# Attention and experts in one part, with the first slot of rows ahead of the last batch's routing

## The chip, the cores and the metric

The kernel runs on one core of one Trainium2 chip. The metric is the device time of one execution in microseconds, the median over several executions. Times inside a profile are microseconds from the start of the span.

## What is computed

Attention with a threshold (4 batches, 8 heads, 576 positions, head size 64), then a layer of 8 experts with one expert per row (2304 rows of 512), then a dense layer with softplus (512 to 2048 to 512).

```python
scores = scale * np.matmul(q, k.transpose(0, 1, 3, 2))
scores = np.where(scores >= scores.max(-1) - tau, scores, -1e9)      # per row
attn   = softmax(scores);  x = (attn @ v), heads side by side         # [2304, 512]
logits = normalized(x) @ normalized(expert_emb).T / moe_tau           # [2304, 8]
e      = argmax(logits);   gate = softmax(logits)[e]
x      = gate * (relu(x @ w1[e]) @ w2[e])                             # 512 -> 1024 -> 512
out    = softplus(x @ w_in) @ w_out
```

## The kernel before, in words

It consists of three functions, each with its own set of PSUM tensors: `attention`, `experts` and `last_layer`. Each one opens a block with one program per engine (SyncE, TensorE, ScalarE, VectorE, GpSimd). A block ends on every engine only when all five programs of it have ended, and the next one starts from there. Inside a block, order between engines comes from semaphores that are written out by hand; each engine goes through its own program in order.

`attention` goes over 32 heads in a software pipeline of steps. When the eight heads of a batch b are done, VectorE picks each row's expert (`choose_a`, `choose_b`), TensorE counts rows by a product with a triangular matrix (`rank`, L410), VectorE makes the row's place out of it (`places`, L654), and GpSimd scatters the batch's rows of x to a DRAM tensor `rows_in` (`scatter`, L828, five indirect DMAs of up to 128 rows), where each expert has its own region of 2304 + 128 rows. For batches 0 to 2 this lies inside the pipeline. For the last batch it stands behind it, followed by `tables` (L667) on VectorE, which works out for each of 25 slots of 128 rows which expert it belongs to and where its rows start. An expert's last slot is filled up with rows of zeros: SyncE waits for the counts (L308), reads each expert's end from SBUF into a register and writes 128 rows of zeros behind it (L311, eight DMAs of 256 KB, each from a tile of 256 columns that is read twice), and waits for all of them. TensorE runs 26 warm-up products behind the last rank (L445).

`experts` goes over the 25 slots. Per slot: `x_T` transposes the rows (L1068), ScalarE (`x_hi`) and VectorE (`x_lo`) split them into a high and a low half, `up` does the first layer (L1087 to L1089, 24 products of 512 columns), ScalarE and VectorE do the relu of one half each, `h_T` transposes (L1096), both engines split again, and `down_` does the second layer (L1111 to L1113, 24 products). The order on TensorE is up(s), x_T(s+1), down_(s-1), h_T(s). SyncE loads the rows of slot s+2 once x_T(s) is done (L966) and stores what a slot gives (L970). At its start TensorE runs nine warm-up products and x_T(0), up(0), while ScalarE first takes the sums of squares of the last batch's five chunks and VectorE the gates of all rows (`gates`); x_hi(0) and x_lo(0) stand behind these.

The weights come through GpSimd: for each expert two loads of 2 MB from DRAM into `raw` (L1001), two DMA copies of 2 MB from `raw` into `ring` (`cast`, L1022), and two subtractions in four pieces that give the low halves (`split`, L1009). The ring holds two experts, so expert j's cast waits for the second layer of expert j-2's last slot. Expert 0's weights and the first `raw` half of expert 1 are there from the attention; at L1025 GpSimd waits for the last scatter and the last sum of squares, since the other half of `raw` holds x until then. Plain DMAs of GpSimd run on the queue q0 (software_dynamic), those of SyncE on q1 (hardware_dynamic).

Of the kernel before, what the change touches and what calls it, by code (L numbers as in the profile page):

```python
# [4 lines left out]
F32 = mybir.dt.float32  # L5
# [70 lines left out]
class Routing:  # L76


    def __init__(self, nc, sem, ar):
# [8 lines left out]
        self.ends = ar("ends", [1, 8], I32)  # L88
        self.s_x = sem("s_x")
# [9 lines left out]
def attention(nc, sem, pb, areas, ident, XF, XR, raw, ring, first, rt, emb_sb, qT, kT, v, tau, emb, moe_tau, w1, w2, xs_dram):  # L99

    ar, ar2 = areas
    OW = D + E
# [16 lines left out]
    square = ar("square", [P, DM], F32)  # L119
    IE = ar("IE", [P, H, 2, OW], F32)  # L120
    LP = [ar(f"LP{i}", [P, CH, H, E], F32) for i in range(2)]
# [32 lines left out]
    past, pastw = (t[0:1, 0:SLOTS * E].rearrange("o (s e) -> o s e", e=E) for t in (q_in[0], k_in[0]))  # L154
# [7 lines left out]
    pre = ar2("pre", [P, E + 1, E], F32)  # L162
    lower = ar2("lower", [P, E + 1, E], F32)
# [5 lines left out]
    rank_ps = t_ps[:, BANK - (CH + 1) * E:BANK]  # L169

# [57 lines left out]
    s_x, s_sq, s_lr, s_scat = rt.s_x, rt.s_sq, rt.s_lr, rt.s_scat  # L228

# [35 lines left out]
    with block:  # L265
        @block.sync
        def _(sp):
# [23 lines left out]
            def step(i):  # L291
# [8 lines left out]
                if i == 2:  # L300
                    sp.wait_ge(s_con, CONSTS)
                    sp.dma_start(xs_dram[E * CAP:E * CAP + (E - 1) * P, :].rearrange("(p s) (h d) -> p (s h) d", p=P, h=2),
                                 zeros[:, :].unsqueeze(1).to_broadcast([P, 2 * (E - 1), DM // 2])).then_inc(s_zero, 16)

            next_q_k(-2)
            stages(step)

            sp.wait_ge(s_tail, 1)  # L308
            for e in range(E):
                at = sp.value_load(tail_row[0:1, e:e + 1], min_val=0, max_val=E * CAP - P)  # L310
                sp.dma_start(xs_dram[bass.ds(at, P), :].rearrange("p (h d) -> p h d", h=2),  # L311
                             zeros[:, :].unsqueeze(1).to_broadcast([P, 2, DM // 2])).then_inc(s_zero, 16)
            sp.wait_ge(s_zero, 16 * (E + 1))

        @block.tensor
        def _(pe):
# [122 lines left out]

            pe.wait_ge(s_pad, 1)  # L440
# [3 lines left out]
            pe.wait_ge(rt.s_w[0], 1)  # L444
            warm_up(nc, sc_ps[0][:, 0:BANK], unit(0), 26)  # L445

        @block.scalar
        def _(act):
# [92 lines left out]
            act.preload_act_table_set("exp_and_others")  # L541
            stages(step)

        @block.vector
        def _(dve):
# [108 lines left out]
            def places(b, turned):  # L654
# [10 lines left out]
                nc.vector.tensor_copy(rt.place[:, b, :], plf[:, :]).then_inc(s_place, 1)  # L665

# [41 lines left out]

            stages(step)
# [4 lines left out]
            tables()  # L714

        @block.gpsimd
        def _(pool):
# [110 lines left out]
            def scatter(b, chunks):  # L828
                pool.wait_ge(s_place, b + 1)
                pool.wait_ge(s_x, X_OPS * H * (b + 1))  # L830
                for c in chunks:
# [46 lines left out]
            stages(step)  # L878
            scatter(B - 1, range(CH))


def sum_squares(nc, act, rt, XF, XR, square, b, c):
    n = CH * b + c
    act.wait_ge(rt.s_x, 2 * H * (b + 1))
    if n:
        act.wait_ge(rt.s_sq, n)
    rows = P if c < FULL else REM
    src = XF[:, b % 2, c, :] if c < FULL else XR[0:REM, b % 2, :]
    nc.scalar.activation(square[0:rows, :], src, ACT.Square,
                         accum_out=rt.ss[0:rows, b, c:c + 1]).then_inc(rt.s_sq, 1)  # L890


def experts(nc, sem, pb, start, ident, XF, XR, raw, ring, rt, gate, dest, w1, w2, w_in, w_out, xs_dram, ys_dram):

    sl = Arena(nc, start)
    xs = [sl(f"xs{i}", [P, DM], F32) for i in range(2)]
    xth = sl("xth", [P, KD, P], F32R)
    xtl = sl("xtl", [P, KD, P], F32R)
    hr = sl("hr", [P, F1], F32)
    hth = sl("hth", [P, KF1, P], F32R)  # L900
    htl = sl("htl", [P, KF1, P], F32R)
    ys = [sl(f"ys{i}", [P, DM], F32) for i in range(2)]
    square = sl("square2", [P, DM], F32)
    nrm = sl("nrm", [P, B, CH], F32)
    rn = sl("rn", [P, B, CH], F32)
    lgn = sl("lgn", [P, B, CH, E], F32)
    lgm = sl("lgm", [P, B, CH], F32)
    exs = sl("exs", [P, B, CH, E], F32)
    esum = sl("esum", [P, B, CH], F32)
    rowf = sl("rowf", [P, B, CH], F32)  # L910
    rowi = sl("rowi", [P, B, CH], I32)
    back = sl("back", [P, B, CH], F32)
    past = sl("past2", [P, B, CH, E], F32)
    g20 = sl("g20", [P, B, CH], F32)
    grem = sl("grem", [P, 2, 2], F32)
    drem = sl("drem", [P, 2, 2], I32)
    assert sl.at <= raw[0].manual_at - 2 * 4 * DM

    tr = pb("b_tr", [P, BANK], F32)
    h_ps = [pb(f"b_h{i}", [P, BANK], F32) for i in range(2)]  # L920
    ht_ps = [pb(f"b_ht{i}", [P, BANK], F32) for i in range(2)]
    y_ps = pb("b_y", [P, BANK], F32)
    wu_ps = pb("b_wu", [P, BANK], F32)

    s_tick = sem("s_tick")
    s_nrm = sem("s_nrm")
    s_d = sem("s_d")
    s_lgs = sem("s_lgs")
    s_exp = sem("s_exp")
    s_g = sem("s_gate")  # L930
    s_gd = sem("s_gd")
    s_xs = [sem(f"s_xs{i}") for i in range(2)]
    s_tx = sem("s_tx")
    s_xh = sem("s_xh")
    s_xt = sem("s_xt")
# [729 lines left out]
```

## Time and profile before

| | us |
|---|---|
| median of 3 runs (1121.36 to 1124.04) | 1121.58 |
| the profiled execution | 1121.44 |
| its span | 1119.8 |
| TensorE busy, of the span | 1060.4 (95%) |
| VectorE | 597.4 (53%) |
| ScalarE | 557.7 (50%) |
| GpSimd | 522.5 (47%) |

Attention runs to about 336, the experts from about 353 to 684, the last layer from there. In the page's picture of the span in 40 slices of 28 us each digit is the busy share of a slice in tenths, and PEclk the clock that was granted to TensorE. The slices of 308 to 364 us are the two of PE with 8 and 5 where the others have 9, and the only one of PEclk with 7:

```profile
PE   4999999999985999999999996999999999999997
PEclk9999999999997999999999998999999999999999
```

### The profile page before, as it was taken

How to read it: one execution, taken by the hardware profiler on the slowest of the kernel's cores; microseconds unless marked ns; L12 is line 12 of the kernel's file. 1: busy time of each engine (PE TensorE's matmuls, PEld its weight loads, DVE VectorE, ACT ScalarE, POOL GpSimd, SP SyncE). 2: the span in 40 equal slices, each digit the busy share in tenths (PEclk: the TensorE clock that was granted, in tenths of full speed). 3: DMA queues.
4: the chain of work that ended last, by engine and by line, in shares of the span. 5: the costliest groups of instructions: out<-in, count | busy, mean ns of one | idle time of the engine just before them, and what ended most of it. 6: DMA issues, size and time to landing. Idle time of an engine off the chain costs nothing. (4 is left out here: it accounts for less than half of the span.)

```text
span 1119.8 us, 18294 instructions
## 1 busy us (share of the span) xinstructions
PE 1060.4 (95%) x5811; PEld 849.2 (76%) x5812; DVE 597.4 (53%) x1226; ACT 557.7 (50%) x1029; POOL 522.5 (47%) x496
## 2 busy tenths in 40 slices
PE   4999999999985999999999996999999999999997
PEld 3777777777754788888888884788788788788886
DVE  5888888888852221212121214756565555656564
ACT  5888888897862222222122215545445444445453
POOL 7666787876622617644764471232223123122222
PEclk9999999999997999999999998999999999999999
DMA  3577242353205767777677762000100100010010
GB/s 108 160 230 231 64 123 81 106 160 81 67 15 186 285 195 236 286 280 256 225 293 294 244 219 100 1 29 10 38 20 20 37 9 26 2 38 20 1 38 20
DMA packets 59939, 135.36 MB, mean 121 GB/s; under 512 B 24280, under 2 KB 28120, under 8 KB 57056
## 3 DMA queue, kind: packets, MB, share of 16 engines
q0 software_dynamic: 14496, 84.94, 21.9%
q1 hardware_dynamic: 45376, 49.58, 14.8%
q8 instruction: 35, 0.57, 0.2%
q14 instruction: 32, 0.26, 0.1%
HBM read 76.83 MB, written 19.92 MB: 86 GB/s over the span
## 5 line engine op out<-in xcount | busy, mean ns | idle before, releaser
L1389 POOL TENSOR_TENSOR gl<-rc,gh 128x512 fp32r<-128x512 f32 (+1 forms) x80 | 92.9, 1182 | 300.6 <-ACT gh L1517 300.6
L1009 POOL TENSOR_TENSOR ring<-raw,ring 128x1024 f32 (+1 forms) x64 | 151.1, 2391 | 46.7 <-DMA ring<-raw 46.6
L579 DVE TENSOR_REDUCE nmx<-sc_ps 128x1 f32<-128x576 f32 x160 | 120.4, 753 | 41.0 <-PE sc_ps L332 40.6
L455 ACT ACTIVATE ering<-sc_ps,nmx 128x576 f32<-128x576 f32 x160 | 118.1, 738 | 15.3 <-DVE nmx L579 13.8
L1567 DVE TENSOR_SCALAR rc<-c_h 128x512 f32<-128x512 f32 (+1 forms) x80 | 51.0, 638 | 137.4 <-ACT ea L1504 135.8
L1420 PE MATMUL c_h<-c_xT,ring 128*128 128x512 f32 (+2 forms) x320 | 120.8, 378 | 3.1 <-DVE c_xT L1541 3.1
L331 PE MATMUL sc_ps<-khl,qhh 128*128 128x288 f32 x320 | 106.0, 346 | 15.9 <-POOL khl L795 12.2
L1421 PE MATMUL c_h<-c_xT,ring 128*128 128x512 f32 (+2 forms) x320 | 120.8, 378 | 0.0
L1504 ACT ACTIVATE ea<-c_h 128x512 f32<-128x512 f32 (+1 forms) x80 | 44.5, 556 | 151.0 <-PE c_h L1422 151.0
L1422 PE MATMUL c_h<-c_xT,ring 128*128 128x512 f32 (+2 forms) x320 | 119.6, 374 | 0.0
L1435 PE MATMUL c_o<-ring,gh 128*128 128x512 f32 x288 | 115.4, 401 | 1.3 <-POOL gl L1389 1.3
L1437 PE MATMUL c_o<-ring,gl 128*128 128x512 f32 x288 | 114.0, 396 | 0.0
L1436 PE MATMUL c_o<-ring,gh 128*128 128x512 f32 x288 | 114.0, 396 | 0.0
L472 ACT ACTIVATE pT<-t_ps 128x512 f32<-128x512 f32 (+1 forms) x160 | 90.4, 565 | 39.4 <-PE t_ps L349 31.4
L601 DVE SCALAR_TENSOR_TENSOR prob<-sc_ps,thr,ering 128x576 f32<-128x576 f32 x128 | 104.0, 813 | 6.8 <-PE o_ps L366 0.4
L1251 DVE TENSOR_TENSOR htl<-b_ht,hth 128x512 fp32r<-128x512 f32 x50 | 32.2, 687 | 131.8 <-ACT hth L1158 131.8
L331 PEld LDWEIGHTS sc_ps<-khl,qhh 128*128 128x128 f32 x320 | 61.3, 191 | 45.6 <-issue 35.5
L381 PE MATMUL o_ps<-pT,v 128*64 128x288 f32 (+1 forms) x640 | 91.6, 416 | 1.1 <-ACT pT L472 1.1
L332 PE MATMUL sc_ps<-khl,qll 128*128 128x288 f32 x320 | 91.0, 299 | 0.0
L1087 PE MATMUL b_h<-ring,xth 128*128 (+1 forms) x200 | 82.5, 412 | 4.8 <-DVE xtl L1240 4.4
L1111 PE MATMUL b_y<-ring,hth 128*128 x200 | 81.2, 406 | 1.9 <-DVE htl L1251 1.9
L349 PE MATMUL t_ps<-ident,prob 128*128 128x128 f32 x512 | 78.4, 276 | 2.1 <-issue 2.0
(206 smaller groups left out, 2290.8 us busy)
## 6 DMA issues: line engine op xcount, KB each, us to landing
ring<-raw POOLq DMA_DIRECT2D x16, 2048.0 KB, 10.3
raw<-in_moe_w_dram POOLq DMA_DIRECT2D x14, 2048.0 KB, 9.7
q_in<-in_q_dram SPq DMA_DIRECT2D x64, 144.0 KB, 2.8
k_in<-in_k_dram SPq DMA_DIRECT2D x64, 144.0 KB, 2.9
xs<-rows_in SPq DMA_DIRECT2D x25, 256.0 KB, 3.6
slots_out<-ys SPq DMA_DIRECT2D x25, 256.0 KB, 4.3
v<-in_v_dram SPq DMA_DIRECT2D x32, 128.0 KB, 2.7
first<-in_moe_w_dram SPq DMA_DIRECT2D x2, 2048.0 KB, 11.5
```

Source lines behind the costliest of these rows:

```text
L331: nc.tensor.matmul(out[:, h, :], qhh[n % 3][:, c * P:(c + 1) * P], k, start=True, stop=False)
L455: nc.scalar.activation(flat(ering[g % 2]), halves(sc_ps[g % NS]), ACT.Exp, bias=nmx[:, g % 4, 0:1]).then_inc(s_e, 1)
L579: nc.vector.reduce_max(nmx[:, at, 0:1], halves(sc_ps[g % NS]), AX_XY, negate=True).then_inc(s_max, 1)
L601: nc.vector.scalar_tensor_tensor(out=flat(prob[n % 2][c]), in0=halves(sc_ps[g % NS]), scalar=thr[:, g % 4:g % 4 + 1], in1=flat(ering[g % 2 ...
L1009: ins = nc.gpsimd.tensor_tensor(ring[:, bass.ds(side, 1), 2 * u + 1, w].rearrange("p o w -> p (o w)"), raw[u][:, w], ring[:, bass.ds(side, ...
L1389: nc.gpsimd.tensor_tensor(gl[:, fc % 4, 0:n], rc[fc % 2][:, 0:n], gh[:, fc % 4, 0:n].bitcast(F32), ALU.subtract).then_inc(s_gl, 1)
L1420: nc.tensor.matmul(h_ps[fc % 2][:, 0:n], w_hi, x_hi, start=kc == 0, stop=False)
L1421: nc.tensor.matmul(h_ps[fc % 2][:, 0:n], w_hi, x_lo, start=False, stop=False)
L1422: ins = nc.tensor.matmul(h_ps[fc % 2][:, 0:n], w_lo, x_hi, start=False, stop=kc == KD - 1)
L1435: nc.tensor.matmul(o_ps[t][:, :], g_hi, w_hi, start=fc == 0, stop=False)
L1436: nc.tensor.matmul(o_ps[t][:, :], g_hi, w_lo, start=False, stop=False)
L1437: ins = nc.tensor.matmul(o_ps[t][:, :], g_lo, w_hi, start=False, stop=fc == KF2 - 1)
```

## The change

The functions `attention` and `experts` become one, `attention_experts`, with one block; the PSUM tensors of the experts are now banks of the attention's three score tensors, and the experts' SBUF tiles overlay the attention's as before. With that:

- VectorE, behind the places of batch 2, writes to `early` the number of scatters that slot 0 has to wait for: those of three batches if expert 0 has at least 128 rows by then, else all.
- SyncE zeroes rows 0 to 127 of `rows_in` during the attention, and GpSimd's first scatter waits for it. At the attention's end SyncE waits for `early`, loads slot 0's rows, and then writes the eight tails, now from a tile `blank` of 512 columns. Then come the load of slot 1's rows, that of slot 2, the four small copies of gates and places (L978, L979 before), the load of slot 3.
- TensorE loses both sets of warm-up products (26 and 9). Behind the last rank come x_T(0), up(0), h_T(0), six of the eight columns of down_(0), x_T(1), the other two, up(1), x_T(2), h_T(1), and then the loop from slot 2 as before.
- ScalarE takes two of the last batch's sums of squares, x_hi(0), the other three, relu(0), h_hi(0), the gates' parts, x_hi(1). VectorE takes x_lo(0) ahead of `tables`, and `gates` behind h_lo(0).
- GpSimd issues the cast of expert 1's first half as soon as the tables are there, behind its own scatters and ahead of the wait for their landing; then the load of w2 of expert 1, the split, the load of w1 of expert 2, and only then the cast and the split of expert 1's second half.

```diff
@@ sync, behind the attention's steps
-            sp.wait_ge(s_tail, 1)
+            sp.wait_ge(s_early, 1)
+            need = sp.value_load(rt.early[0:1, 0:1], min_val=16 * CH * (B - 1), max_val=16 * CH * B)
+            sp.wait_ge(s_scat, need)
+            sp.wait_ge(s_qlo, HEADS)
+            sp.dma_start(xs[0][:, :], xs_dram[0:P, :]).then_inc(s_xs[0], 16)
+            sp.wait_ge(s_tail, 1)
+            sp.wait_ge(s_blank, 1)
+            sp.wait_ge(s_xs[0], 16)
             for e in range(E):
                 at = sp.value_load(tail_row[0:1, e:e + 1], min_val=0, max_val=E * CAP - P)
-                sp.dma_start(xs_dram[bass.ds(at, P), :].rearrange("p (h d) -> p h d", h=2),
-                             zeros[:, :].unsqueeze(1).to_broadcast([P, 2, DM // 2])).then_inc(s_zero, 16)
-            sp.wait_ge(s_zero, 16 * (E + 1))
+                sp.dma_start(xs_dram[bass.ds(at, P), :], blank).then_inc(s_zero, 16)
+            sp.wait_ge(s_zero, 16 * (E + 2))
+            sp.wait_ge(s_scat, 16 * B * CH)
+            sp.wait_ge(rt.s_tab, 1)
+            sp.dma_start(xs[1][:, :], xs_dram[bass.ds(row_of(1), P), :]).then_inc(s_xs[1], 16)
+            load(0, 0)
+            sp.wait_ge(s_g, 1)
...
@@ tensor
             rank(B - 1)
-            pe.wait_ge(rt.s_w[0], 1)
-            warm_up(nc, sc_ps[0][:, 0:BANK], unit(0), 26)
+            x_T(0, 0)
+            up(0, 0)
+            h_T(0)
+            down_(0, 0, range(KF1 - 2))
+            x_T(1, 1)
+            down_(0, 0, range(KF1 - 2, KF1))
+            pe.wait_ge(rt.s_tab, 1)
+            up(1, expert_of(1))
+            x_T(2, 0)
+            h_T(1)
@@ scalar
             stages(step)
+            for c in range(2):
+                sum_squares(nc, act, rt, XF, XR, square, B - 1, c)
+            x_hi(0)
+            for c in range(2, CH):
+                sum_squares(nc, act, rt, XF, XR, square, B - 1, c)
+            relu(0)
+            h_hi(0)
+            gate_parts()
+            x_hi(1)
+            act.wait_ge(s_lp, HEADS)
+            y_out(0, 0)
+            relu(1)
+            x_hi(2)
+            h_hi(1)
@@ vector
+                if b == B - 2:
+                    link(nc.vector.tensor_scalar(short[:, :], after[0:1, 0:1], float(P), float(16 * CH), ALU.is_lt, ALU.mult))
+                    nc.vector.tensor_scalar(rt.early[0:1, 0:1], short[:, :], float(16 * CH * (B - 1)), None,
+                                            ALU.add).then_inc(s_early, 1)
...
             stages(step)
+            dve.wait_ge(s_t, CH * (HEADS - 1))
+            nc.vector.memset(blank, 0.0).then_inc(s_blank, 1)
             choose_a(B - 1)
             choose_b(B - 1)
             places(B - 1, CHUNKS)
             nc.vector.tensor_copy(tail_row[:, :], rt.base[B % 2][0:1, :]).then_inc(s_tail, 1)
+            x_lo(0)
             tables()
+            relu(0)
+            h_lo(0)
+            gates()
+            x_lo(1)
@@ gpsimd
+            pool.wait_ge(s_scat, 16 * CH * (B - 1))
             scatter(B - 1, range(CH))
-            pool.wait_ge(rt.s_scat, 16 * B * CH)
-            pool.wait_ge(rt.s_sq, B * CH)
-            load_raw(1, raw2, w2_v[1])
             pool.wait_ge(rt.s_tab, 1)
-            expert(1, ((raw1, w1_v[2]), (raw2, w2_v[2])))
+            pool.wait_ge(s_pv, HEADS)
+            cast(0, 1, 1)
+            pool.wait_ge(rt.s_scat, 16 * B * CH)
+            pool.wait_ge(rt.s_sq, B * CH)
+            load_raw(1, raw2, w2_v[1])
+            split(0, 1, 1)
+            load_raw(0, raw1, w1_v[2])
+            cast(1, 1, 1)
+            split(1, 1, 1)
+            load_raw(1, raw2, w2_v[2])
```

## Rows read from the trace of the kernel before

**Rows 1.** The chain that ended last: start, length, what; its first piece.

```profile
684.54 0.85 issue
```

**Rows 2.** Busy time in stretches: stretch, length, engines' busy time, clock, DMA share, GB/s.

```profile
357.50:362.10 4.60, 0.22 (x2) 0.00 (x0) 3.02 (x11) 2.99 (x5) 1.53 (x2) 0.86 0.60 164
362.10:367.40 5.30, 5.25 (x12) 4.18 (x13) 0.00 (x0) 0.00 (x0) 0.00 (x0) 0.50 1.04 368
372.80:680.00 307.20, 305.31 (x1455) 249.37 (x1456) 64.64 (x97) 66.36 (x120) 172.23 (x94) 1.00 0.71 249
```

**Rows 3.** Timeline of TensorE: start, length, engine, line, operation, tiles, count, idle before.

```profile
335.92 0.70 PE L417 MATMUL t_ps<-oh,ones_sq 128*128 128x40 f32 x5
...
352.85 4.18 PE L74 MATMUL b_wu<-ring 128*128 128x512 f32 x9 [8.60 <-PEq L265]
...
362.15 0.80 PE L1087 MATMUL b_h<-ring,xth 128*128 128x512 f32 x1 [4.43 <-DVE xtl L1240]
...
370.12 0.41 PE L1089 MATMUL b_h<-ring,xtl 128*128 128x512 f32 x1
...
372.81 0.50 PE L1087 MATMUL b_h<-ring,xth 128*128 x1 [0.35 <-issue]
...
385.38 0.47 PE L1087 MATMUL b_h<-ring,xth 128*128 x1
...
397.94 0.48 PE L1087 MATMUL b_h<-ring,xth 128*128 x1
```

**Rows 4.** Timeline of SyncE's DMA issues: tail writes, rows of slots 0 and 1.

```profile
339.02 11.46 SPq L311 DMA_DIRECT2D rows_in<-zeros  x8
352.80 0.36 SPq L973 DMA_DIRECT2D xs<-rows_in  x1
353.94 0.37 SPq L975 DMA_DIRECT2D xs<-rows_in  x1
```

**Rows 5.** Views of lines L311, L975 and L966, in this order: issue, landing.

```profile
L311 SPq DMA_DIRECT2D rows_in<-zeros x8: 549/552/667, 339.0 to 349.9; - x8
...
DMA to landing us min/median/max: 2.4/2.9/3.5
...
DMA to landing us min/median/max: 3.1/3.1/3.1
...
DMA to landing us min/median/max: 2.5/3.8/14.3
```

**Rows 6.** Timeline of GpSimd: last scatter, first load of weights, first split.

```profile
343.05 0.90 POOL L834 DMA_INDIRECT rows_in<-XR,place  x1 [0.31 <-issue]
...
357.46 0.98 POOL L1001 DMA_DIRECT2D raw<-in_moe_w_dram  x1 [13.51 <-ACT square L889]
...
373.17 9.47 POOL L1009 TENSOR_TENSOR ring<-raw,ring 128x1024 fp32r<-128x1024 f32 x4 [4.10 <-DMA ring<-raw]
```

**Rows 7.** DMA queues (packets, MB, share) in 338:346, 413:418, 453:456 (two rows), 449:450.

```profile
q1 hardware_dynamic: 827, 0.80, 30.6%
...
q0 software_dynamic: 96, 1.57, 104.0%
...
q0 software_dynamic: 53, 0.87, 87.5%
q1 hardware_dynamic: 51, 0.10, 10.3%
...
q1 hardware_dynamic: 101, 0.19, 50.4%
```

**Rows 8.** Timeline of VectorE: gates (wait and last), low half of slot 0's second input.

```profile
358.43 0.18 DVE L1221 TENSOR_SCALAR rn<-nrm 128x20 f32<-128x20 f32 x1 [3.89 <-ACT nrm L1142]
...
361.34 0.16 DVE L1233 COPY gate<-g 128x16 f32<-128x16 f32 x1
...
372.69 1.29 DVE L1251 TENSOR_TENSOR htl<-b_ht,hth 128x512 fp32r<-128x512 f32 x2 [0.37 <-ACT hth L1158]
```

More of the change, by code:

```diff
@@ L153, in attention @@
     en_sb = p4[1][0:E, 0:DM + D]
-    past, pastw = (t[0:1, 0:SLOTS * E].rearrange("o (s e) -> o s e", e=E) for t in (q_in[0], k_in[0]))
+    past, pastw = (p4[1][0:1, i * SLOTS * E:(i + 1) * SLOTS * E].rearrange("o (s e) -> o s e", e=E) for i in range(2))
+    blank = p4[0][:, 0:DM]
     assert ar.at <= raw[0].manual_at - 2 * 4 * DM, (ar.at, raw[0].manual_at - 2 * 4 * DM)
@@ L315, in _ @@
+            load(1, 1)
+            store(0, 0)
+            with sp.Fori(2, SLOTS - 4, 2) as s:
+                for u in range(2):
+                    load(s + u, u)
+                    store(s + u - 1, 1 - u)
+            load(SLOTS - 3, 0)
+            for s in range(SLOTS - 4, SLOTS):
+                store(s, s % 2)
+            sp.wait_ge(s_gd, 64)
+            sp.wait_ge(s_yst[0], 16 * (SLOTS - SLOTS // 2))
+            sp.wait_ge(s_yst[1], 16 * (SLOTS // 2))
         @block.tensor
@@ L443, in _, with slot @@
             rank(B - 1)
-            pe.wait_ge(rt.s_w[0], 1)
-            warm_up(nc, sc_ps[0][:, 0:BANK], unit(0), 26)
+            x_T(0, 0)
[8 more added lines that the diff above has]
+            h_T(1)
+            def slot(s, p, last=False):
+                up(s, expert_of(s))
+                if not last:
+                    x_T(s + 1, 1 - p)
+                down_(s - 1, expert_of(s - 1))
+                h_T(s)
+            with pe.Fori(2, SLOTS - 2, 2) as s:
+                slot(s, 0)
+                slot(s + 1, 1)
+            slot(SLOTS - 1, 0, last=True)
+            down_(SLOTS - 1, expert_of(SLOTS - 1))
         @block.scalar
@@ L713, in _, with slot @@
             nc.vector.tensor_copy(tail_row[:, :], rt.base[B % 2][0:1, :]).then_inc(s_tail, 1)
+            x_lo(0)
             tables()
+            relu(0)
+            h_lo(0)
+            gates()
+            x_lo(1)
+            def slot(s, last=False):
+                relu(s)
+                if not last:
+                    x_lo(s + 1)
+                h_lo(s)
+            with dve.Fori(1, SLOTS - 1) as s:
+                slot(s)
+            slot(SLOTS - 1, last=True)
         @block.gpsimd
@@ L1626, in build @@
             areas = Arena(nc, work.manual_at), Arena(nc, ring_at + 4 * 4 * QUARTER)
[L1627 to L1631 removed]
+            attention_experts(nc, sem, lambda *a: banks.enter_context(nc.psum_tensor(*a)), areas, ident, XF, XR, raw,
+                              ring, first, rt, gate, dest, emb_sb, q, k, v, tau, moe_emb, moe_tau, w1, w2, w_in, w_out,
+                              xs_dram, ys_dram)
         with ExitStack() as banks:
```

506 lines of the change are left out of this document (222 added, 284 removed).

## The prediction, made before the changed kernel was run

> **What bounds the kernel now.** I read the chain of waits first. Its first piece starts at 684.54 us, in the last layer [rows 1]: everything before hangs on the ends of earlier parts, so the seam that the diff rewrites has to be read engine by engine. Next the busy time by stretch [rows 2]. From 372.8 to 680 TensorE is busy 305.3 of 307.2 us: the slots of the experts are bound by TensorE, one each 12.56 us (385.38 to 397.94 [rows 3]), and a slot that starts x us earlier ends the kernel x us earlier, as long as rows and weights come in time. Ahead of it the same view has TensorE nearly idle (0.22 of 4.60 us) and then at half clock (0.50) until 367.4.
>
> The timeline of TensorE [rows 3] gives the seam its price. The last batch's rank products end at 335.92 + 0.70 = 336.6. 26 warm-up products follow, then 8.60 us of waiting for the end of the part; nine more warm-up products at 352.85; 4.43 us of waiting for the low half of the first slot's rows, which VectorE computes behind the gates; the first slot's first layer from 362.15 to 370.5, twelve of its 24 products at half clock. Slot 1 starts at 372.81, slot 2 at 385.38. So 48.8 us lie between the rank and slot 2 for two slots of work. I measure the change by the start of slot 2: both kernels run the same loop from there, and both have slots 0 and 1 done but for slot 1's second layer.
>
> What held the part open until 352 is SyncE: eight writes of 256 KB of zeros (the tails of the experts' rows), issued from 339.02 for 11.46 us [rows 4], 1.56 us apart, landing 2.9 us after issue [rows 5], so at about 352.4. Only then came xs for slot 0 (352.80) and slot 1 (353.94).
>
> **The change, part by part.**
>
> *Slot 0 ahead of the routing.* Expert 0 has 237 rows after three batches (the reference's argmax, counted), more than 128, so SyncE waits for three batches' scatters only and the rows of slot 0 are in place before the rank. From 336.6: four transposes, ScalarE's copy, VectorE's subtraction, about 2.5 us, first layer from 339.1. Its clock: at least 5.7 us (24 products at 0.235: a slot of 12.56 us has 48 of them and 1.3 us of transposes), at most the 8.2 us of before [rows 3]; I take 8.2, since TensorE stood still from 333 on. The second layer starts 11.8 us behind the first's start, as before (372.69 + 1.29 less 362.15 [rows 3, 8]): 350.9. Its first 18 products end at 355.2. With a fast clock all this is 2.5 us earlier; the next term covers it.
>
> *Slot 1's rows, which end last.* The transposes of slot 1 come next on TensorE, and everything behind them queues in order: two columns of slot 0's second layer, slot 1 and the loop. Their load stands on SyncE behind the eight tail writes. These now have 128 runs of 2 KB instead of 256 of 1 KB. An issue of 128 runs takes 0.36 us against 0.55 [rows 4, 5], so they start 1.37 us apart and the eighth at 339.0 + 7 x 1.37 = 348.6. With free DMA engines it lands at 351.5, the load goes 0.8 us later (353.16 to 353.94 in rows 4) and lands in 3.1 [rows 5]: 355.4, just when TensorE asks. That is the lower bound.
>
> The engines are not free any more. Before, GpSimd's first 2 MB transfer was issued at 357.46 [rows 6]; now the cast of expert 1's first weights is issued right behind the last scatter, at 343.05 + 0.90 + 0.3 = 344.3 [rows 6], and the load of w2 once the scatters have landed, at about 347. In the 8 us to 346 SyncE's queue moved 827 packets of 1 KB [rows 7], 3.2 of its 8 writes; at the new pace I take 3.7, which leaves 4.3 x 8 = 34 packets of 2 KB per engine. From 346.3 on (some 2 us from issue to first packet, an estimate from the 2.9 us in which a whole write lands) the cast runs with 8 packets of 16 KB per engine. Beside such packets SyncE's queue moved 51 in 3 us, one per engine per us, and in 413 to 418, with a load of rows outstanding, none [rows 7]. At 53 to 96 packets of the cast in 3 to 5 us the cast's 128 last 6.7 to 7.2; with nothing beside it perhaps less, I take 6 us and 4 packets passed. That leaves 30 at 352.3. Beside a load of weights, whose packets are of 4 KB and less, SyncE's queue moves 101 in a us [rows 7], 6.3 per engine: 4.8 us, 357.1. Receipt and issue take 1.0, the load of rows 3.1 to 3.8 [rows 5] beside the end of the w2 load: slot 1's rows are there at 362.
>
> The Trainium skill ("DMA: Bandwidth & Descriptors", Queues, rings and completion order) says that a DMA engine goes round-robin between the queues that have work, a packet at a time. By that rule 8 of SyncE's packets per engine pass during the cast, not 4, and slot 1's rows come 4/6.3 = 0.6 us earlier; the stretch of 413 to 418 goes against it, the one of 453 to 456 with it, so the sum stays as it is.
>
> From there: transposes at half clock 0.9, ScalarE and VectorE 1.5, beside them the six products left of slot 0 (6 x 0.43 = 2.6): slot 1 starts at 365.4. TensorE has then been idle since 355.2, longer than the 4.6 us of before, so I give it the 5.3 us at half clock that followed then (362.1 to 367.4 in rows 2), here from 362.1 as well: five products of slot 1 at 0.43, nineteen at 0.235, end at 372.0. From the last product of a first layer to the next slot's start were 372.81 less 370.5 = 2.3 us. Slot 2 starts at 374.3, not 385.38: **11.1 us earlier**. In general the gain is 373.1 less the landing of slot 1's rows.
>
> *Gates behind slot 0.* They begin on VectorE at 350.9. Before, they ran from 352.85 to 361.5, with 3.89 us of it waiting for ScalarE's squares and table [rows 8]. The squares now lie beside the first layer, one table load stays in the wait: done by 356.3, before slot 1's rows. Cost 0; if rows came at 355.4, they would set slot 1's start to 357.9.
>
> *Experts' weights.* Expert 1's first weights: cast landed by 354, split 9.5 us [rows 6], ready at 364 for slot 3 at 386.9. Its second are cast behind that split: load of w1 for expert 2 (about 6 us) and cast (6 to 8) from 366, split, ready at 389 for 405. 16 us of slack. Cost 0, above it what is late.
>
> *Small edits in the attention.* Two VectorE operations behind batch 2's places: 0.35 us, at worst all on the path. One write of zeros more at 43 us, behind which loads of q and k queue: 0 to 1 us, I take 0, they are ordered a head ahead. The blank memset falls into VectorE's 8 us gap before 334. The first scatter's wait has long been met. 26 and 9 warm-up products go: they were inside the waits.
>
> Sum: 1121.44 (the profiled execution, span 1119.8 and 1.6 around it) - 11.1 + 0.3 = 1110.6; the median of the runs is 0.1 above the profiled one: **1110.7 us**. The bounds: 19.5 earlier with the rows at 355.4 (385.38 less 357.9 + 5.7 + 2.3), so 1102.2; and the rows held to the end of GpSimd's traffic.
>
> **Rivals.**
> A. SyncE's queue is not held up: landing at 351.5 and 355.4 as worked out. For it: in 338 to 346 both queues shared the engines and the writes kept their 2.9 us [rows 5, 7]. Against: those were scatter packets of 2 KB; with 16 KB packets loads of rows took up to 14.3 us. 1102.2. Chance 0.17.
> B. It moves nothing until cast and w2 load are through: 346.3 + 8 + 6 = 360.3, 34 packets at 8 per us to 364.6, rows at 369.5 beside the next load. Gain 3.6: 1118. Chance 0.12.
> C. Slower: as B, but slot 1's load, issued at 365.6, meets the load of w1 for expert 2 and the cast behind it, which GpSimd issues at 364 to 365, and takes the longest landing of such a load, 14.3 us [rows 5]. Rows at 379.9, gain 373.1 - 379.9 = -6.8: 1128.5. It decides from a landing after 373.1, that is an issue after 364 with over 9 us. Against it: three of my steps would have to be late together. 0.07, and 0.05 for a landing so near 373 that nothing shows.
> D. The early slot doesn't happen because expert 0 would need the last batch: then the tail writes start only when its load has landed, near 350, slot 1's rows land near 366, 1115. The count of 237 is against it: 0.03.
> The forecast itself, landing between 358 and 366, has 0.56.
>
> **How the numbers follow.** This kernel's runs agree within 0.3% (3.4 us), the least that tells from no change. Faster by more: the forecast, A, D, and most of B, 0.87. Within 0.3%: the near-373 case and the rest of B, 0.06. Slower: 0.07. The range holds forecast, A and most of B: 1101.5 to 1118.5.
>
> **What would show it.** In the changed kernel's timeline of TensorE: the first layer of slot 0 near 339, a gap ahead of slot 1's transposes of about 7 us ended by the DMA of xs, half clock behind it, slot 2 at 374 to 375, then 12.56 us a slot with no waits for weights. On SyncE's queue: eight writes 1.37 us apart, and a last landing near 357, well over 2.9 us after issue. Wrong if that gap is absent (A), or if it ends after 369 (B, C), if slots wait for split weights, or if the attention's last rank product isn't at 336 to 337.

## The result, and the profile after

The changed kernel takes 1112.65 us (median of 4 runs, 1111.63 to 1114.24), the one before in the same session 1121.8 (4 runs): ratio 0.991, 95% interval 0.990 to 0.9925. A second set of runs gave 1112.71 against 1122.55, 0.990 (0.9885 to 0.992). The forecast was 1110.7, range 1101.5 to 1118.5. The profiled execution took 1111.63, its span is 1110.0, 9.8 less than before's 1119.8.

TensorE's timeline of the changed kernel, at the places of [rows 3] (start, length, engine, line, operation, tiles, count, idle before):

```profile
339.00 0.26 PE L535 MATMUL t_ps<-oh,upper 128*128 128x48 f32 x1 [2.93 <-issue]
339.10 0.70 PE L537 MATMUL t_ps<-oh,ones_sq 128*128 128x40 f32 x5
339.66 0.67 PE L566 MATMUL sc_ps<-ident,xs 128*128 128x128 f32 x4
341.74 0.80 PE L582 MATMUL sc_ps<-ring,xth 128*128 128x512 f32 x1 [1.41 <-DVE xtl L1006]
...
353.48 0.52 PE L610 MATMUL sc_ps<-ring,hth 128*128 128x512 f32 x1 [1.57 <-DVE htl L1017]
...
367.88 1.11 PE L566 MATMUL sc_ps<-ident,xs 128*128 128x128 f32 x4 [8.39 <-DMA xs<-rows_in]
...
379.18 0.50 PE L582 MATMUL sc_ps<-ring,xth 128*128 x1 [0.33 <-issue]
```

Slot 0's transposes (339.66) follow the rank products at once; its first layer starts at 341.74, 20 us before that of [rows 3]. Then 8.39 us of standing still, ended by the DMA of slot 1's rows. The first layer of slot 2 is at 379.18 against 385.38, 6.2 us earlier. But the rank itself stands at 339.10, not 335.92: the attention ended 3.2 us later. Counted from the rank, slot 2 is 9.4 us earlier.

SyncE's DMA issues, as in [rows 4]: the eight tail writes, slot 1's rows:

```profile
341.63 10.40 SPq L412 DMA_DIRECT2D rows_in<-p  x8
363.29 0.37 SPq L416 DMA_DIRECT2D xs<-rows_in  x1
```

GpSimd's timeline, as in [rows 6]: last scatter, cast of expert 1's first weights, load of its second, first split:

```profile
346.84 0.90 POOL L1165 DMA_INDIRECT rows_in<-XR,place  x1 [0.30 <-issue]
347.74 0.61 POOL L1239 DMA_DIRECT2D ring<-raw  x1
352.43 0.94 POOL L1218 DMA_DIRECT2D raw<-in_moe_w_dram  x1 [4.09 <-DMA rows_in<-XR,place]
358.57 9.27 POOL L1226 TENSOR_TENSOR ring<-raw,ring 128x1024 fp32r<-128x1024 f32 x4 [5.20 <-DMA ring<-raw]
```

Views of the changed kernel's lines L412 and L416, as in [rows 5] (issue in ns, landing):

```profile
L412 SPq DMA_DIRECT2D rows_in<-p x8: 332/332/407, 341.6 to 351.6; - x8
DMA to landing us min/median/max: 2.1/3.4/10.9
...
DMA to landing us min/median/max: 4.5/4.5/4.5
```

The eighth write was issued at 351.6 and landed 10.9 us later, at 362.5. Its landing released the load of slot 1's rows (363.29), which took 4.5 us: 367.8, where TensorE's gap ends. All of the gap is this chain.

DMA queues of the changed kernel, as in [rows 7], in 350:356, in 356:362 and (q1 alone) in 360:362 (packets, MB, share of 16 engines; q0 carries GpSimd's transfers, q1 SyncE's):

```profile
q0 software_dynamic: 135, 1.86, 87.3%
q1 hardware_dynamic: 119, 0.24, 12.0%
...
q0 software_dynamic: 287, 1.30, 68.0%
q1 hardware_dynamic: 309, 0.55, 27.6%
...
q1 hardware_dynamic: 13, 0.02, 2.2%
```

From 350 to 356 the cast's packets (1.86 MB in 135, 14 KB each) hold the engines and SyncE's queue moves 119 packets of 2 KB in 6 us. Behind the cast it moves 309 in 6 us beside the load of w2, 296 of them in the first four and 13 in the last two.

Busy time in stretches of the changed kernel, as [rows 2] (stretch, length, TensorE's, its loads', VectorE's, ScalarE's, GpSimd's busy time, granted clock, DMA share, GB/s):

```profile
341.70:347.10 5.40, 5.36 (x13) 4.22 (x14) 2.62 (x13) 1.40 (x4) 4.18 (x5) 0.51 0.78 288
353.40:357.30 3.90, 3.82 (x10) 3.01 (x11) 3.15 (x15) 2.33 (x4) 0.00 (x0) 0.56 1.01 332
357.30:367.80 10.50, 2.18 (x10) 1.44 (x8) 0.64 (x4) 0.00 (x0) 9.23 (x4) 0.82 0.84 281
380.00:677.00 297.00, 292.67 (x1398) 239.56 (x1396) 61.15 (x92) 63.83 (x115) 163.78 (x89) 1.00 0.69 249
```

The slots are bound by TensorE as before (292.67 of 297 us; the rest is 1.9 us of waiting in the last slot and 2.4 behind its end); both layers of slot 0 begin at half clock; and in 357.3 to 367.8 it works 2.18 of 10.5 us.

From the profiles I read four numbers for every kernel of this study, since the span alone mixes effects: the start of the last rank's products; from there to the transposes of slot 3, where the loop runs evenly; from there to the last layer's first warm-up product; and from there to the end of the span.

```
kernel                        span   rank   to slot 3  to last layer  to end
before                       1119.8  335.8    55.3        293.6       435.1
changed                      1110.0  339.0    45.9        292.8       432.3
a1 changed, again            1112.1  339.0    47.3        293.0       432.8
a2 cast behind slot 1's rows 1113.6  338.9    36.2        306.8       431.7
a3 two tails first           1114.5  339.6    46.3        296.5       432.2
a4 no early slot             1120.3  338.9    55.5        292.8       433.0
b1 before, again             1121.6  337.4    55.7        293.6       435.0
b2 early cast                1101.7  337.0    39.1        293.0       432.7
b3 constants later           1109.6  336.9    47.0        292.8       432.9
b4 before, no warm-ups       1124.2  340.0    55.5        293.6       435.1
c1 before, ring 32 B on      1122.4  339.5    56.2        294.4       432.3
c2 changed, ring as before   1111.2  335.9    46.7        293.6       435.1
c3 early cast, constants     1103.7  337.1    40.3        294.4       432.0
```

The first two lines give the balance of the 9.8 us: attention +3.2, seam -9.4, experts -0.8, last layer -2.8. The diff rewrites neither the evenly running loop of the experts nor the last layer, so the experiments had four things to explain.

### The profile page after: what moved, and what is told of

Read it like the earlier page. It is cut to its first block and busy times, and to the rows that moved or that the text cites. A ratio compares the mean times of both kernels' runs of the same rounds, so it can differ in the third digit from the quotient of the medians.

```text
span 1110.0 us, 18204 instructions
## 1 busy us (share of the span) xinstructions
PE 1048.2 (94%) x5776; PEld 843.0 (76%) x5777; DVE 600.4 (54%) x1229; ACT 557.4 (50%) x1029; POOL 524.9 (47%) x496
## 5 line engine op out<-in xcount | busy, mean ns | idle before, releaser
L1017 DVE TENSOR_TENSOR htl<-sc_ps,hth 128x512 fp32r<-128x512 f32 x50 | 32.2, 686 | 127.4 <-ACT hth L751 127.4
L451 PEld LDWEIGHTS sc_ps<-khl,qhh 128*128 128x128 f32 x320 | 61.6, 192 | 45.6 <-issue 36.4
L610 PE MATMUL sc_ps<-ring,hth 128*128 (+1 forms) x200 | 82.5, 412 | 3.5 <-DVE htl L1017 3.5
L582 PE MATMUL sc_ps<-ring,xth 128*128 (+1 forms) x200 | 82.2, 411 | 1.7 <-DVE xtl L1006 1.4
## 6 DMA issues: line engine op xcount, KB each, us to landing
ring<-raw POOLq DMA_DIRECT2D x16, 2048.0 KB, 10.3
first<-in_moe_w_dram SPq DMA_DIRECT2D x2, 2048.0 KB, 11.1
```

What stands on the lines that cost most here:

```text
L451: nc.tensor.matmul(out[:, h, :], qhh[n % 3][:, c * P:(c + 1) * P], k, start=True, stop=False)
```

## Experiments: what holds slot 1's rows

**a1, the change once more.**

> The changed kernel once more, so that the others have it beside them on the same chip. In its first profile the attention was 3.2 us late from its first head on (two VectorE operations on 8 partitions took 2.19 and 2.23 us instead of 1.22 and 0.26, while GpSimd's memsets beside them were not held up), and the experts' loop and the last layer ran 3.6 us faster (12.53 us a slot instead of 12.56, c_h products 0.229 us apart instead of 0.233). If both are luck of a run, this profile has them otherwise; if they belong to the changed program, it has them again. The time: 1111.6 to 1114.3. The gap ahead of slot 1's transposes: 8.4 us again, ended by the DMA of xs.

Measured: 1112.71 (1111.68 to 1113.87). The gap ahead of slot 1's transposes is 10.3 us, 1.9 more than expected. The rank stands again at 339.0.

**a4, no early slot.** SyncE waits for all scatters before it loads slot 0's rows; everything else is the change.

```
-            sp.wait_ge(s_scat, need)
+            sp.wait_ge(s_scat, 16 * B * CH)
```

> Slot 0's rows wait for all 20 scatters instead of 15; all else as in the changed kernel. It tells what the early slot is worth and what the single part alone brings. Theory: the last scatter lands near 349 without tail writes beside it, slot 0's rows are there at 352 to 355 beside the cast, and the tail writes start only then (their wait for that load stands ahead of them), so slot 1's rows come at about 371 to 375; between them TensorE has 15 us for slot 0's work of about 20, so slot 2 starts at 383 to 386 and the kernel takes 1117 to 1120. Rival (the early slot brings nothing since slot 1's rows end last anyway): 1112 to 1114 as with it.

Measured: 1121.86 (1118.87 to 1123.15, 10 runs), ratio to before 0.9988 (0.9977 to 0.9998). From the rank to slot 3 it takes 55.5 us, as before. TensorE's timeline, at the transposes of slot 1:

```profile
376.92 1.12 PE L566 MATMUL sc_ps<-ident,xs 128*128 128x128 f32 x4 [5.99 <-DMA xs<-rows_in]
```

So without the early slot all the rest of the change gives nothing at the seam, and with it 8.2 to 9.6 us. This is not what one part instead of two would give by itself: in the new order SyncE's tail writes and VectorE's tables stand behind slot 0's rows, so here the tail writes begin 11 us later than in the change (352.73 against 341.63), the cast 10 us later (357.93 against 347.74), and slot 1's rows come 9 us later (376.9 against 367.9). One part with the old order of this work was not run. The time lies above the expected 1117 to 1120.

**a2, the cast behind slot 1's rows.** GpSimd waits for them before it issues the cast of expert 1's first weights.

```
+            pool.wait_ge(s_xs[1], 16)
             cast(0, 1, 1)
```

> GpSimd waits for slot 1's rows before it issues expert 1's first cast and the load of w2. Theory (the cast's 16 KB packets hold up SyncE's tail writes): the last tail write lands about 3 us after issue instead of 10.9, slot 1's rows are there at about 358.5 (with the attention of the first profile), TensorE's gap of 8.4 us goes, slot 2 starts near 370 instead of 379.2. The weights then come later: expert 1's first at 375 for slot 3 at 382, its second and with them expert 2's first at about 422 for slot 6 at 420, so 2 to 3 us come back there. Net 6 us faster than the changed kernel, about 1106.5. Rival (the tail writes are slow by themselves, by their issues and by writing to DRAM): rows at 367 as before, and the time the same or up to 5 us slower, since the weights are later.

Measured: 1116.52 (1114.05 to 1120.0), ratio 0.994. SyncE's timeline of this kernel:

```profile
341.49 9.68 SPq L412 DMA_DIRECT2D rows_in<-p  x8
353.81 0.37 SPq L416 DMA_DIRECT2D xs<-rows_in  x1
```

Its view of line L412, the tail writes:

```profile
DMA to landing us min/median/max: 2.1/3.4/3.7
```

What its TensorE waited for from 360 to 690 (us in total, times, longest):

```profile
PE sc_ps L582 <- POOL ring L1226: 8.2, 4, 6.5
```

With nothing but scatters beside them the tail writes land within 3.7 us instead of 10.9, slot 1's rows are issued 9.5 us earlier, the gap is gone and slot 3 comes 36.2 us after the rank, 10 to 11 earlier than in the change. That confirms that GpSimd's transfers hold SyncE's queue; which part the cast has in it and which the load of w2, put off with it, this run doesn't tell. The kernel is slower all the same, 10 us over the expected 1106.5: the cast of expert 1's first weights is now issued 9.3 us later (357.07 against 347.74), and GpSimd's chain for one expert (two loads, two casts, two splits) is no shorter than TensorE's three slots: its first splits start at 494.67 and 533.13, 38.5 us apart, three slots are 37.5. So the delay is never made up. TensorE pays 6.5 us of it in one wait for a split at slot 6, where I had expected 2 to 3, and 0.4 to 0.9 in each of four others. From slot 3 to the last layer it takes 306.8 us instead of 292.8: 9.0 us of the 14 are these waits, nearly 2 the products at half clock behind the longest, 1.5 a longer wait ahead of the last layer; the rest is open. The weights' slack, which I had put at 16 us, was real for expert 1 in the change, but it is not 16 us everywhere: in a1 the first weights of slot 6 were split at 424.8 for use near 430.7, under 6 us ahead.

**a3, two tails first.** The tails of experts 0 and 1 go ahead of slot 1's rows, that of expert 2 ahead of slot 2's, the other five behind.

```
-            for e in range(E): ...
+            tails(range(0, 2))
...
             sp.dma_start(xs[1] ...)
+            tails(range(2, 3))
...
             load(0, 0)
+            tails(range(3, E))
...
+            sp.wait_ge(s_zero, 16 * (E + 2))
```

> SyncE writes only the tails of experts 0 and 1 ahead of slot 1's rows (slot s belongs to an expert no higher than s), that of expert 2 ahead of slot 2's rows, and the other five after that, ahead of slot 3's. GpSimd is as in the changed kernel. Theory: what is left ahead of slot 1's rows is the landing of the last scatter (at most 352.4) and one load of 256 KB beside the cast: there at 357 to 361, against 359.3 when TensorE asks. Slot 2 starts near 370 to 372; weights as before, so 7 to 9 us faster than the changed kernel: 1103.5 to 1105.5. Rival (the cast starves the load itself as well, 8 packets per engine at one a us, or none until it is through): rows at 362 to 364 and a gain of 4 to 5: 1108.

Measured: 1115.24 (1114.27 to 1116.7), ratio 0.9925. SyncE's timeline of this kernel:

```profile
342.79 1.49 SPq L413 DMA_DIRECT2D rows_in<-p  x2
352.25 0.37 SPq L419 DMA_DIRECT2D xs<-rows_in  x1
354.04 0.33 SPq L413 DMA_DIRECT2D rows_in<-p  x1
365.29 0.35 SPq L396 DMA_DIRECT2D xs<-rows_in  x1
366.40 4.70 SPq L413 DMA_DIRECT2D rows_in<-p  x5
...
381.65 0.36 SPq L396 DMA_DIRECT2D xs<-rows_in  x1
```

TensorE's, at the transposes of slots 1 and 3:

```profile
362.54 0.66 PE L573 MATMUL sc_ps<-ident,xs 128*128 128x128 f32 x4 [1.54 <-DMA xs<-rows_in]
...
385.80 1.12 PE L573 MATMUL sc_ps<-ident,xs 128*128 128x128 f32 x4 [5.53 <-DMA xs<-rows_in]
```

Six writes fewer stand ahead of the rows, and still the load issued at 352.25 lands only at 362.5: it is itself under the cast. The single tail behind it lands 10.5 us after its issue. Slot 2's rows still come in time, those of slot 3 don't: their load waits for the five tails, beside which the next cast runs (issued at 369.20), and goes only at 381.65. TensorE waits 5.53 us for it and then starts at half clock. So rows came 6 us sooner behind the rank than in the change, slot 3 did not, and 1103.5 to 1105.5 was missed by 10; the rival had the starved load right, and not the price at slot 3. It isn't the number of writes; what SyncE issues in those ten microseconds waits for GpSimd's 4 MB.

**b2, the cast before the scatters.** If both must pass, the cast should go where the engines are idle: from 329 to 341 they are. Its source is loaded in step 20 and its target only overlays score operands. GpSimd issues it in its last step of the attention. Its split comes right behind the scatters, and the load of w2 behind the split, at 356.62 instead of 352.43. The definition of `cast` moves ahead of the steps, which is not shown here.

```
                 den_add(i - 1)
+                if i == HEADS + 1:
+                    pool.wait_ge(s_sc, CH * HEADS)
+                    cast(0, 1, 1)
                 write_x(i - 2)
...
-            cast(0, 1, 1)
+            split(0, 1, 1)
             pool.wait_ge(rt.s_scat, 16 * B * CH)
             pool.wait_ge(rt.s_sq, B * CH)
             load_raw(1, raw2, w2_v[1])
-            split(0, 1, 1)
-            load_raw(0, raw1, w1_v[2])
             cast(1, 1, 1)
+            load_raw(0, raw1, w1_v[2])
```

> The change, with the cast of expert 1's first weights issued by GpSimd near 331, as soon as the last scores are done, while the DMA engines are idle, so that it has landed before the last scatters; its split comes right behind the scatters (347.7 to 357), then the load of w2 for expert 1, its cast, and only then the load of w1 for expert 2. Theory (the cast's 16 KB packets starve SyncE's queue): the eight tail writes run beside nothing but scatters and land near 354.6 as in the run with the late cast, slot 1's rows near 358.5, no gap ahead of slot 1's transposes, slot 2 starts near 370 instead of 378 to 379, and since the weights are now early as well, no slot waits for split weights: about 1103.5, ratio 0.983. Rival 1 (not the cast but the scatters or the row size hold the tail writes): they land near 360 as before, 1112. Rival 2 (expert weights late again, since w2 for expert 1 is loaded behind the split, 5 us later than in the change): a wait for split weights at slot 4 or 6 gives the gain back, 1108 to 1116. Rival 3: the cast beside the end of the attention slows v or the scatters: rank later than 340.

Measured: 1104.26 (1101.25 to 1106.79), ratio 0.983 (0.980 to 0.986). GpSimd's timeline of this kernel:

```profile
328.50 0.65 POOL L1216 DMA_DIRECT2D ring<-raw  x1
346.48 9.45 POOL L1203 TENSOR_TENSOR ring<-raw,ring 128x1024 fp32r<-128x1024 f32 x4
356.62 0.97 POOL L1195 DMA_DIRECT2D raw<-in_moe_w_dram  x1 [0.69 <-POOL ring L1203]
```

SyncE's:

```profile
340.24 9.74 SPq L412 DMA_DIRECT2D rows_in<-p  x8
352.69 0.37 SPq L416 DMA_DIRECT2D xs<-rows_in  x1
```

TensorE's, at the first layers of slots 1 and 2:

```profile
361.47 0.49 PE L582 MATMUL sc_ps<-ring,xth 128*128 x1 [1.25 <-DVE xtl L1006]
...
370.36 0.49 PE L582 MATMUL sc_ps<-ring,xth 128*128 x1 [1.09 <-issue]
```

The tail writes land within 4.0 us, slot 1's rows in 2.7, the gap is gone, slot 2 starts at 370.36 (expected: near 370) and no slot waits for weights. It beats both kernels, by 8.4 us the change (1112.65) and by 19 the one before in its session (1123.07). This is the cleanest proof of the cause: the same transfers, all of them made, in another order. It doesn't part the cast from the load of w2 either, since that load too begins only when the tail writes are through; the queue rows of the change have SyncE's packets few beside both, 119 in six us beside the cast and 13 in two beside the load.

## Experiments: where the other microseconds are

**b1, the kernel before once more.**

> The kernel before, once more. It asks about two differences that the diff doesn't explain. (1) In the change, VectorE's two scalings of the expert embeddings took 2.2 us each (8 rows of 512 and of 64), and everything behind them came some 3 us late; in the one profile of before they took 1.22 and 0.26. If that is the program's (the order in which GpSimd's constants fall beside them), this profile shows about 1.2 and 0.3 again and the last rank product ends near 336.6. If it is chance, it may show 2.2 as well and the rank near 340. (2) The last layer's steps were 11.66 us a pair before and 11.54 in the change, a slot 12.56 and 12.52: if that belongs to the program, this profile shows 11.66 and 12.56 again. The time should be that of before, 1121.4 to 1124.

Measured: 1122.99 (1121.69 to 1125.88, 10 runs). The rank is at 337.4 here, 1.5 later than in the first profile; slots and last layer take the same as before to 0.1 us. VectorE's two scalings are as short as in the first profile (1.29 and 0.29), so these 1.5 us have another source, which stays open. The attention's end is partly chance of the execution, the pace of the experts and of the last layer belongs to the program.

**b3, GpSimd's constants later.** In the change's profile VectorE's two scalings of the expert embeddings took 2.19 and 2.23 us, as GpSimd filled its constants. VectorE's timeline of the changed kernel:

```profile
20.14 2.19 DVE L877 TENSOR_SCALAR p<-emb_sb,es 8x512 f32<-8x512 f32 x1
22.26 2.23 DVE L878 TENSOR_SCALAR p<-emb_sb,es 8x64 f32<-8x64 f32 x1
```

GpSimd's beside it:

```profile
22.43 0.65 POOL L1077 TENSOR_SCALAR_AFFINE_SELECT IE<-IE 128x512 f32<-128x512 f32 x1
```

VectorE's in b3:

```profile
20.09 0.47 DVE L877 TENSOR_SCALAR p<-emb_sb,es 8x512 f32<-8x512 f32 x1
20.49 0.24 DVE L878 TENSOR_SCALAR p<-emb_sb,es 8x64 f32<-8x64 f32 x1
```

```
                 if i == 0:
+                    pool.wait_ge(s_en, 2)
                     constants()
```

> The change, with GpSimd's constants begun only when VectorE's two scalings of the expert embeddings are done. Theory (GpSimd's memsets beside them stretch those two VectorE operations from about 1.5 us together to 4.4): they take about 1.2 and 0.3 again, or less, TensorE's wait for the embeddings' transposition shrinks from 4.1 to 5.5 us to 2.5 or less, the rank is near 336.5 to 337.5, and the kernel 2 to 3 us shorter: 1109.5 to 1111. Rival (the memsets only fill a wait that is set by something else, or the constants that now come later hold back the first head themselves): rank still near 340 or later, 1112.7 or up to 1 us more.

Measured: 1111.98 (1110.54 to 1112.91). The scalings take 0.47 and 0.24 us with GpSimd still, and the rank is at 336.9: 8 by 64 numbers had cost 2.23 us because of the neighbour. The first eviction behind them (`os<-o_ps`) starts at 34.8, 35.2, 36.1 and 36.2 us in the profiles where the pair took 1.5 to 1.6 us, at 38.2 to 38.9 where it took 4.3 to 4.4, at 36.2 and 36.4 where the constants wait, and the rank follows it by 300.6 to 301.3 us in every one. Of the attention's 3.2 us the pair of scalings explains some 2 (start at 38.2 in the change, 36.2 here). The rest is of the size of the scatter that b1 shows, 34.8 and 36.1 in two profiles of one kernel with the pair alike. The median gained only 0.7 against a1, inside the scatter of either, and 1111.98 lies outside the expected 1109.5 to 1111: the gain is shown in the profile, not in the time. The Trainium skill ("SBUF — State Buffer", SBUF: two separate sides) says that VectorE and GpSimd share a pair of ports to SBUF as an exclusive lock: a VectorE operation of a mode that uses it or a GpSimd operation, whichever starts first, holds it for the whole instruction, and the other is blocked. The rows agree in that one of the two waits: GpSimd's operation at 22.43 keeps its length (0.65 us, 0.66 in the kernel before) while the scaling of 8 by 64 beside it takes 2.23. They also show several of GpSimd's instructions in a row going ahead of one waiting VectorE operation.

**b4, the kernel before without its 35 warm-up products.**

> The kernel before without its 26 warm-up products behind the rank and without the 9 ahead of slot 0; nothing else differs. As I put them in the prediction they cost and gave nothing: TensorE at half clock for the same first layer of slot 0 with or without them, 1121.4 to 1122.6, ratio 0.999 to 1.001. Rival (they kept the clock up or brought it up sooner): without them the half clock lasts longer behind 362, 1123 to 1126.

Measured: 1124.34 (1121.66 to 1129.08), ratio 1.001 (0.9993 to 1.0028). Its first layer of slot 0 starts 26.3 us after the rank, with the warm-ups in b1 also 26.3, and in both its first thirteen products run at half clock. At the seam the warm-ups did nothing; the higher median is not told apart from none, and the rank of its profile (340.0) is a late one.

**c1 and c2, the ring's address.** The new table of the change, 32 bytes, stands ahead of the ring in SBUF, so that the ring starts at byte 96832 of the partition, a multiple of 64, instead of 96800. c1 is the kernel before with 32 unused bytes there, c2 the change with its table behind the ring.

```
+        ar("pad", [P, 8], F32)
         ring_at = ar.at
```

> The kernel before with 32 unused bytes ahead of the ring of weights in SBUF, nothing else. The ring then starts at byte 96832 of the partition instead of 96800, as in the change, where a new table of 32 bytes (the one that says whether the first slot may go early) stands ahead of it. Theory (the 2.1 to 2.8 us of the last layer and the 0.7 us of the experts that the change won where the diff touches nothing come from where the ring lies, a multiple of 64 or not): the last layer takes 432.2 to 433.0 us from its first product to the end instead of 435.0, a slot 12.51 instead of 12.55, and the time falls by about 3 us: 1119.5 to 1120.5, ratio 0.997. Rival (it comes from something else of the program, say the place of its code or two parts in one): 435.0 and 12.55 as before, 1122 to 1123.5, ratio 1.

> The change with that 32-byte table behind the ring instead of ahead of it, so that the ring starts at byte 96800 again as in the kernel before. Theory: the last layer takes 435.0 us again and a slot 12.55, the time rises by about 3 us over the change's: 1115 to 1116.5. Rival: 432.3 to 433.0, 1112.7.

Measured: c1 1121.72 (1120.84 to 1124.04), ratio 0.999 (0.998 to 1.000); c2 1112.68 (1112.05 to 1115.63), ratio 0.992. One of the three lines of the last layer's first products, in 750 to 1050 (busy us, mean ns), of b1, then of c1, then of c2:

```profile
L1420 PE MATMUL c_h<-c_xT,ring 128*128 x128 | 50.9, 397 | 1.2 <-DVE c_xT L1541 1.2
```

```profile
L1420 PE MATMUL c_h<-c_xT,ring 128*128 x128 | 50.3, 393 | 1.2 <-DVE c_xT L1541 1.2
```

```profile
L1436 PE MATMUL c_h<-c_xT,ring 128*128 x128 | 50.9, 397 | 1.2 <-DVE c_xT L1557 1.2
```

The second line goes from 397 to 393 and back in the same way, the third from 393 to 395 and 394, so these means show the direction only; the lengths of the stages are the measure. In the profiles the theory holds both ways and to the tenth: last layer 432.3 with the ring at 96832 in c1, 435.1 with it at 96800 in c2, a slot 12.513 us against 12.547 (c1: slots at 408.20 and 658.47, twenty apart). The times do not follow: both expectations were missed. c1 came 1.1 us down instead of 3 (0 to 2.1), c2 not up at all. c1's profile shows two reasons of its own: the rank at 339.5 behind a late start (38.5), and in its last slot eight products at half clock, 1.5 us. TensorE's timeline of c1:

```profile
681.00 0.63 PE L1111 MATMUL b_y<-ring,hth 128*128 x1
...
683.99 0.59 PE L1112 MATMUL b_y<-ring,hth 128*128 x1
684.41 0.39 PE L1113 MATMUL b_y<-ring,htl 128*128 x1
```

c2's has an early start, 35.2. Late starts (38.2 and over) are in 6 of the 7 profiles with the ring at 96832 and constants as they were, b2's being the exception, and in 1 of 4 with it at 96800. Some of the attention's buffers lie in the ring's second half and move with it. Whether the address also makes the late start likelier, and so takes back in the attention what it gives in the last layer, stays open: a dozen profiles of single executions can't tell.

**c3, early cast and late constants.**

> The change with both edits tried so far: the cast of expert 1's first weights at 331 and its split right behind the scatters, and GpSimd's constants behind VectorE's scalings of the embeddings. From the two runs: 764.7 us from the last rank product to the end of the span (with the early cast), the rank at 336.9 in every execution instead of 337 to 340. Theory: span 1101.7, time 1103.3, and its runs lie closer together than the 1101.3 to 1106.8 of the early cast alone. Rival (the rank's place in those runs was chance, and waiting with the constants does nothing): the same 1104.3 with the same spread.

Measured: 1104.91 (1104.39 to 1106.39, 5 runs), ratio 0.984 (0.983 to 0.986): the same as b2. The spread is smaller, 2.0 us against 5.5, as the theory of the start has it, but the median did not fall to 1103.3. Its profile has the half clock in the last slot again (294.4 to the last layer), as that of a3 has, and a first layer of slot 1 held by VectorE for 3.61 us. b2 alone is the version to keep.

## Why the prediction held, and where it missed

- *Slot 0 ahead of the routing*: as said. First layer 2.6 us behind the start of the rank's products (all such distances here are counted from that row, 339.10 and 335.92), predicted 3.2; second layer 11.7 behind that, predicted 11.8. The clock is granted at half from 341.7 to 347.1, 5.4 us (0.51), and again from 353.4 to 357.3 (0.56). This second stretch I had not forecast: the 18 products of the second layer took 6.0 us instead of 4.3, hidden here by the wait for slot 1's rows. Where they come in time it shows: in b2 the seam gives 16 us, not the 19.5 of my bound.
- *Tail writes*: 1.43 us apart, predicted 1.37; the eighth issued 12.5 us behind the rank products, predicted 12.7.
- *The queue under the cast*: this term was mis-sized, in two places. I let four packets per engine pass in six microseconds; from 350 to 356 there passed 119 of SyncE's beside 135 of GpSimd's, 7.4 and 8.4 per engine. The Trainium skill ("DMA: Bandwidth & Descriptors", Queues, rings and completion order) has a DMA engine go round-robin between the queues with work, a packet at a time; the trace agrees with it there, against my value. This error was to the pessimistic side. The other was to the optimistic side and larger: I let the rest go at 101 packets a us, read from one single microsecond of [rows 7]; from 356 to 360 there went 74 a us, and from 360 to 362 only 13 in all, beside the load of w2. Why the last packets take so long stays open. The cast also took 10.8 us from issue to landing; I had taken 2 us to its first packet and 6 from there, less than the 6.7 to 7.2 that my rows gave. Together the last tail landed 23.4 us behind the rank products, predicted 21.2.
- *Slot 1's rows*: landing 5.3 us behind the last tail, predicted 4.9. The transposes start 28.8 us behind the rank products, predicted 26.1.
- *Slot 1 and slot 2*: slot 2 starts 11.3 us behind these transposes, predicted 12.3; I had given five of slot 1's products the half clock, and it ended with the last of slot 0's, at 370.9. Sum at the seam: 9.4 us earlier instead of 11.1.
- *Gates behind slot 0*: cost 0, right. In place of the 3.89 us of [rows 8] VectorE waited 0.40, and the last copy ends at 358.0, ten microseconds ahead of the rows.
- *Weights*: cost 0, right: TensorE waits for none in the change. Expert 1's second weights are cast until 384.6 and split by 394.2, wanted at 409.9. a2 shows what it costs when this cover is used up.
- *Attention edits, +0.3*: missed, and with it one of the prediction's own signs of being wrong came true, as the last rank product stood at 339.1 and not at 336 to 337. The rank was 3.2 us late in the profile (b1, b3: partly chance of the execution; the profile I worked from had the earliest start of all). The median less 1.6 and less what lies behind the rank in a profile gives 336.2 and 337.1 for before (its profile, b1), 340.0 and 338.0 for the change (its profile, a1): some 2 us later by the times.
- *Left out*: 3.6 us gained in experts and last layer, in the profiles by 32 bytes ahead of the ring (c1, c2); the times of those two kernels don't bear it out. No step of mine looked at addresses.
- *Warm-ups*: worth nothing, right (b4).

So 1110.7 came within 2 us of 1112.65 with the mechanism right and the seam over-valued by 1.7, and two terms that I had not, a late start (3.2) and a quicker pace (3.6), of about the same size and opposite sign. That these two nearly cancel is luck. Rival A (queue not held) needed the gap absent; it is 8.4 us. B and C needed it to end after 369.

## What to carry to other kernels

When a wait is removed, list what every queue issues in the next ten microseconds: here GpSimd's cast and load, which the merge let go right behind the scatters, took back 7 of the 16 us that the early slot could give (55.5 to 39.1 from rank to slot 3 in b2, 46 to 47 in the change), and moving the cast to where the DMA engines were idle gave them back. A producer chain that just keeps pace with its consumer (38.5 us against 37.5) never makes up a delay, so a transfer can't simply be put off to help another. And compare profiles stage by stage from a common event: two spans alone would have shown 9.8 us as one effect, where there were four.

## What I had not expected of the hardware

- Moving the weights by 32 bytes in SBUF, off or onto a multiple of 64, goes with a last layer of 435.1 or 432.3 us and a slot of 12.547 or 12.513 in the profiles, both ways (c1, c2). The medians of the two kernels did not follow.
- A VectorE scaling of 8 by 64 numbers takes 0.24 us alone and either 0.26 to 0.29 or 2.23 beside GpSimd's constants. Kernels that are alike up to there differ in it (the change 2.23, b2 0.28; before 0.26, b4 2.23); both profiles of the kernel before had the short one and both of the change the long one, so no run shows one program with both.
- Some eight products of 128x512 at half clock inside the last slot (a3, c1, c3), 1.5 us more. In all three, TensorE had stood still for 1.88 us at most six products before; so it had in before and the change, whose last slots ran at the full clock.
